# Half-loaded filters completed by a ScalarE copy, and a new order of the first DMA requests, in a fused spectral filter and two-layer kernel

**Profile.** How to read it: one execution, slowest core, us unless ns; L and a number is a source line. 1 busy time by engine, 2 the same in 40 slices (tenths; PEclk the granted TensorE clock), 3 DMA queues, 4 the chain that set the end, 5 groups by cost and what they waited for, 6 DMA issues and landing times.

```text
span 1082.7 us, 13578 instructions
## 1 busy us (share of the span) xinstructions
PE 1076.4 (99%) x4798; PEld 880.9 (81%) x4798; DVE 754.1 (70%) x941; ACT 756.9 (70%) x1141; POOL 326.7 (30%) x383
## 2 busy tenths in 40 slices
PE   8999999999999999999999999999999999999998
PEld 4666888888888888888888888888888888888887
DVE  6999676776766766676676766666675675666665
ACT  0455688888888898898888566566666666666654
POOL 4868411525615615615220220120121021020000
PEclk9999999999999999999999999999999999999999
DMA  9755200401401301302244401101101101100001
GB/s 285 237 182 184 96 1 2 142 27 49 147 27 55 141 28 65 136 23 76 108 161 148 143 1 39 39 1 39 39 1 39 39 1 38 39 1 1 39 1 39
DMA packets 34084, 77.29 MB, mean 71 GB/s; under 512 B 3936, under 2 KB 20320, under 8 KB 34016
## 3 DMA queue, kind: packets, MB, share of 16 engines
q1 hardware_dynamic: 28256, 67.07, 18.0%
q10 hardware_dynamic: 5760, 9.35, 2.6%
HBM read 46.36 MB, written 30.04 MB: 71 GB/s over the span
## 4 chain that ended last, share of the span: by engine, by line
PE 98%; DMA 1%; SPq 1%; issue 0%; ACT 0%
PE ps L506 47%; PE ps L495 14%; PE ps L497 14%; PE ps L496 14%; PE ps L459 3%; PE ps L427 2%; PE ps L435 2%; PE ps L444 1%; DMA x_ring<-x_dev 1%; PE ps L446 0%; PE ps L447 0%; SPq L315 0%; SPq L322 0%; PE ps L529 0%; PE ps L527 0%; PE ps L525 0%
## 5 line engine op out<-in xcount | busy, mean ns | idle before, releaser
L828 DVE TENSOR_TENSOR g_lo<-e,g_hi 128x502 fp32r<-128x502 f32 (+1 forms) x288 | 280.8, 1003 | 131.5 <-ACT g_hi L712 131.5
L495 PE MATMUL ps<-op_hi,w_hi 128*128 128x502 f32 x672 | 259.6, 386 | 0.0
L497 PE MATMUL ps<-op_lo,w_hi 128*128 128x502 f32 x672 | 259.0, 385 | 0.0
L496 PE MATMUL ps<-op_hi,w_lo 128*128 128x502 f32 x672 | 259.0, 385 | 0.0
L506 PE MATMUL ps<-g_lo,w_hi 128*128 128x502 f32 x764 | 232.7, 385 | 0.0
L506 PE MATMUL ps<-g_hi,w_lo 128*128 128x502 f32 x764 | 232.5, 385 | 0.0
L506 PE MATMUL ps<-g_hi,w_hi 128*128 128x502 f32 x764 | 232.5, 385 | 0.0
L921 POOL TENSOR_TENSOR op_lo<-op_raw,op_hi 128x1004 fp32r<-128x1004 f32 (+1 forms) x48 | 100.5, 2093 | 433.9 <-ACT op_hi L649 433.8
L506 PEld LDWEIGHTS ps<-g_lo,w_hi 128*128 128x128 f32 x764 | 143.2, 188 | 27.5 <-DVE g_lo L828 0.2
L506 PEld LDWEIGHTS ps<-g_hi,w_lo 128*128 128x128 f32 x764 | 143.3, 188 | 27.3
L506 PEld LDWEIGHTS ps<-g_hi,w_hi 128*128 128x128 f32 x764 | 143.3, 188 | 27.2
(11 more groups left out here) (79 smaller groups left out, 1183.9 us busy)
## 6 DMA issues: line engine op xcount, KB each, us to landing
w_parts<-w_out SPq DMA_DIRECT2D x16, 704.0 KB, 3.1
op_raw<-y SPq DMA_DIRECT2D x36, 251.0 KB, 3.7
x_ring<-x_dev SPq DMA_DIRECT2D x32, 192.0 KB, 5.1
y<-ystage SPq DMA_DIRECT2D x12, 502.0 KB, 3.1
w_hi<-w_parts SPq DMA_DIRECT2D x8, 704.0 KB, 4.0
w_lo<-w_parts SPq DMA_DIRECT2D x8, 704.0 KB, 5.4
out_dev<-ystage SPq DMA_DIRECT2D x11, 502.0 KB, 2.9
y<-ystage ACTq DMA_DIRECT2D x18, 235.0 KB, 2.4
```

The source lines that it names most:

```text
L495: pe.matmul(out, w_hi[p][:, cols], hi, start=start, stop=False, skip_group_check=True)
L496: pe.matmul(out, w_lo[p][:, cols], hi, start=False, stop=False, skip_group_check=True)
L497: pe.matmul(out, w_hi[p][:, cols], lo, start=False, stop=True, skip_group_check=True).then_inc(done, 1)
L828: return dve.tensor_tensor(g_lo[:, tiles, :], e[:, tiles, :], f32(g_hi[:, tiles, :]), ALU.subtract)
```

**Starting point.**

| | before |
|---|---|
| median of 3 runs (lowest to highest) | 1084.12 us (1083.33 to 1126.84) |
| profiled execution, its time | 1084.53 us |
| profiled execution, span of the trace | 1082.7 us |
| TensorE matmuls busy | 1076.4 us, 99% of the span |
| VectorE busy | 754.1 us, 70% |
| ScalarE busy | 756.9 us, 70% |
| GpSimd busy | 326.7 us, 30% |
| chain that ended last | PE 98%, DMA 1%, sync queue 1% |
| DMA share and rate in the first fortieth of the span (27 us) | 0.9 and 285 GB/s |
| the same in the second | 0.7 and 237 GB/s |
| mean granted TensorE clock | 1.000 of full speed |

**Computes.**

```python
# x: (2, 3008, 256); filt_r, filt_i: (1505, 256)
X = np.fft.rfft(x, axis=1)
Y = X * (filt_r + 1j * filt_i)[None]
x = np.fft.irfft(Y, n=3008, axis=1).reshape(6016, 256)
# first layer, w_in (256, 2048), w_out (2048, 256)
h = x @ w_in
x = np.where(h > 0, h, np.exp(np.minimum(h, 0)) - 1) @ w_out
# second layer, its own weights
h = x @ w_in2
out = (h * np.clip(h + 3, 0, 6) / 6) @ w_out2
```

**Patch.**

- Of the filters that stay in `f_kept`, numbers 1 to 7 are loaded into partitions 0 to 63 alone (192 KB in place of 384 KB each), and a new `copy_filter` on ScalarE copies the rows to partitions 64 to 127. Both GpSimd and VectorE wait for that copy. Filter 0 is loaded whole as before.
- The first input goes out as the first request of ScalarE's queue, ahead of the signs and filter 0; the second input takes the first one's place on the sync engine's queue, ahead of `BX`.
- Inside the loop over groups, the sync engine requests the input ahead of the filter.
- The first two weight loads of ScalarE's queue are tied to groups 2 and 5 instead of groups 1 and 2.
- The third of the three matmuls on zeros that TensorE does at the very start has 256 columns in place of 512.

```diff
--- before.py
+++ after.py
@@ -210,6 +210,7 @@
         x_loaded = [sem(f"x_loaded{k}") for k in range(XSLOTS)]
         f_kept_loaded = [sem(f"f_kept_loaded{k}") for k in range(GROUPS)]
         f_loaded = [sem(f"f_loaded{k}") for k in range(FSLOTS)]
+        f_copied = sem("f_copied")
         zeroed, pad_stored = sem("zeroed"), sem("pad_stored")
         a_done, x_done, r_done, i_done = sem("a_done"), sem("x_done"), sem("r_done"), sem("i_done")
         spec_ready, prod_ready, back_ready = sem("spec_ready"), sem("prod_ready"), sem("back_ready")
@@ -260,8 +261,10 @@
                        if filter_loaded_at(k) == k and ring_slot(k) == ring_slot(i))
 
         def wait_filter(eng, i):
-            if filter_loaded_at(i) < KEEP_END:
-                eng.wait_ge(f_kept_loaded[i % GROUPS], 16)
+            if filter_loaded_at(i) == 0:
+                eng.wait_ge(f_kept_loaded[0], 16)
+            elif filter_loaded_at(i) < KEEP_END:
+                eng.wait_ge(f_copied, filter_loaded_at(i))
             else:
                 eng.wait_ge(f_loaded[ring_slot(i)], 16 * ring_loads(i))
 
@@ -295,7 +298,7 @@
                 eng.wait_ge(y_stored[t], 16 * s)
 
         def load_step(p):
-            return p + 1 if p < 2 else w_step(p) - 3
+            return w_step(p) - 3
 
         def next_weights(s):
 
@@ -319,7 +322,7 @@
                 c, g = group_of(i)
                 dst = filt(i).rearrange("p a n -> p (a n)")
                 if i < KEEP_END:
-                    sp.dma_start(dst, f_dev[c // B, :, g]).then_inc(f_kept_loaded[i], 16)
+                    sp.dma_start(dst[0:64], f_dev[c // B, 0:64, g]).then_inc(f_kept_loaded[i], 16)
                 elif filter_loaded_at(i) == i:
                     if i >= KEEP_END + FSLOTS:
                         sp.wait_ge(prod_ready, i - FSLOTS + 1)
@@ -362,9 +365,8 @@
                              ystage[:, t].rearrange("p (o t) -> p o t", o=2)[:, :, 0:T]).then_inc(y_stored[t], 16)
 
             sp.dma_start(mat("A"), mats_dev[:, 0:P]).then_inc(mat_loaded["A"], 16)
-            load_x(0)
+            load_x(1)
             sp.dma_start(mat("BX"), mats_dev[:, P:2 * P]).then_inc(mat_loaded["BX"], 16)
-            load_x(1)
             load_x(2)
             sp.dma_start(mats[:, 2 * P:], mats_dev[:, 2 * P:]).then_inc(mat_loaded["back"], 16)
             load_f(1)
@@ -375,10 +377,10 @@
             sp.wait_ge(zeroed, 2)
             sp.dma_start(y0[:, :, TOK:].rearrange("o p t -> p o t"), pad_zero[:]).then_inc(pad_stored, 16)
             for i in range(NG):
+                if i and i + XSLOTS - 1 < NG:
+                    load_x(i + XSLOTS - 1)
                 if i + FSLOTS - 1 < NG:
                     load_f(i + FSLOTS - 1)
-                if i and i + XSLOTS - 1 < NG:
-                    load_x(i + XSLOTS - 1)
                 if i == FIRST_OP - 2:
                     sp.wait_ge(prod_ready, 3 * GROUPS)
                     load_xr(0)
@@ -461,9 +463,9 @@
                 last.then_inc(i_done, 1)
 
             pe.wait_ge(zeroed, 1)
-            for _ in range(3):
-                pe.matmul(ps[:, 0, :], back[:, 0, 0, :], back[:, 0, 0:4, :].rearrange("p j d -> p (j d)"),
-                          start=True, stop=True)
+            for cols in (4, 4, 2):
+                pe.matmul(ps[:, 0, 0:cols * P], back[:, 0, 0, :],
+                          back[:, 0, 0:cols, :].rearrange("p j d -> p (j d)"), start=True, stop=True)
             pe.wait_ge(mat_loaded["A"], 16)
             part_a(0)
             part_a(1)
@@ -636,6 +638,12 @@
                 act.copy(ps_swap[0:64], ps_x(i)[64:P])
                 act.copy(ps_swap[64:P], ps_x(i)[0:64]).then_inc(swap_ready, 1)
 
+            def copy_filter(k):
+
+                act.wait_ge(f_kept_loaded[k], 16)
+                rows = f_kept[:, k].rearrange("p a n -> p (a n)")
+                act.copy(rows[64:P], rows[0:64]).then_inc(f_copied, 1)
+
             def weight_hi(k):
                 act.wait_ge(w_sum, 4 * (k + 1))
                 act.copy(w_hi[k][:], w_raw[:, k % 2, P:12 * P]).then_inc(w_hi_done, 1)
@@ -680,10 +688,14 @@
                 else:
                     act.activation(dst, src, ACT.Relu, bias=3.0).then_inc(ready, 1)
 
+            act.dma_start(x_ring[0:AROWS, 0], x_dev[ORDER[0]][:, 0:GCOL]).then_inc(x_loaded[0], 16)
             act.dma_start(sign[:], sign_dev).then_inc(sign_loaded, 16)
             act.dma_start(f_kept[:, 0].rearrange("p a n -> p (a n)"),
                           f_dev[ORDER[0] // B, :, 0]).then_inc(f_kept_loaded[0], 16)
+            copy_filter(1)
             for i in range(NG + 1):
+                if i + 2 < KEEP_END:
+                    copy_filter(i + 2)
                 n = piece_at(i - 1)
                 if n is not None:
                     evac_piece(n)
```

**Effect.** The kernel needs nearly the same time, 0.39% more.

| | before | changed |
|---|---|---|
| median | 1084.21 us | 1088.6 us |
| lowest to highest of 6 runs | 1083.31 to 1126.84 | 1087.58 to 1130.05 |
| ratio to before, 95% interval | | 1.0039, 1.0029 to 1.005 |
| profiled execution, time and span | 1084.53 and 1082.7 us | 1089.44 and 1087.6 us |

The change makes the kernel 0.39% slower, some 4.2 us.

What follows compares the result with a forecast made beforehand. TensorE was taken to bound the kernel, busy for 99% of the span. From 1084.1 us, 1.3 us of later input waits and 0.3 us of earlier gain were subtracted, giving 1082.5 us, range 1080.9 to 1084.3.

Steps and rivals of the forecast that it cites:

- only TensorE's waits in the first 25 us count: Whole kernel: TensorE is busy 99% of the span; only its waits in the first 25 us can be given back.
- has little else to do: ScalarE during the seven new copies, 6 us in all: said to have little other work; they delay the sign multiplication.
- 1.3 us of waits for later inputs: First matmuls of three groups, from 14.48 to 21.29 us: 0.75, 0.46 and about 0.1 us lost, expected to go.
- 0.9 us ahead of them: Start, ahead of group 1: gain from shorter warm-up and second input (0.51 us late); filter 1 swallows most, 0.3 us counted.
- the shorter warm-up: Matmuls on zeros, ending at about 5.9 us: the shorter third one gives about 0.4 us to the first real matmul.
- takes 7 x 192 KB out: Stretch with DMA engines 0.9 busy: fewer bytes, inputs requested first and weights delayed should remove the 1.3 us.
- seven copies of 0.85 us: ScalarE: seven copies of 64x768 elements, estimated from a 64x384 copy of 0.45 us, 6 us in all.
- about 1.0 us more on the path of filter 1: Filter 1, before its sign multiplication: lands about 0.8 us earlier, copy with waits costs about 1.0 us; group 1 no earlier.
- The way to a slower time: Half-partition transfers take as long as whole ones: filter 1 ready 1.0 us later, inputs no sooner, about 1085.2 us; no separate chance.

**Why the prediction was wrong.**

**Main cause.** The changed kernel took 1088.6 us against 1084.21, because its first weights come so late that ScalarE, and behind it TensorE, waits for them in program order. In the traced execution TensorE lost 3.1 us near 40 us behind ScalarE, which waited until 38.31 us for GpSimd's sums of the second weight piece before it cast that piece (before: cast at 34.27 us, without a wait). With that cast alone put one group later in ScalarE's program (and GpSimd's low part with it), the kernel took 1086.21 us. Two parts of the change make the weights late. By the ratios they cost more together (3.9 thousandths) than one by one (0.9 and 1.5), though the intervals do not quite separate 3.9 from the sum. First, a filter transfer into partitions 0 to 63 occupies the DMA engines nearly as long as one into all 128, and the first weight request stands on ScalarE's queue behind copies that wait for those filters: it leaves at 16.43 us in place of 10.15, and GpSimd's first weight sum moves from 20.97 to 27.50 us. With the loads put into partitions 32 to 95, and twice the copying, the request leaves at 13.01 us, the sum is at 20.93, and the kernel took 1083.61 us; with whole loads and no copies it took 1085.58. Second, the weight requests are tied to later groups. Put back to the old groups alone, the kernel took 1085.38 us: the first sum was at 26.19 us and the second cast at 36.81. What hands the delay of the first piece on to the second is mainly GpSimd's own program (signs and low parts between the two); the second request, which stands behind the cast of the first piece, added 0.17 us in the changed kernel and 2.56 us in the one with whole loads.

**The path that sets the end.** Predicted: TensorE bounds the kernel, only TensorE's waits in the first 25 us count, and what is gained there shifts all that follows. That a shift is kept holds: TensorE was 4.80 us behind at the end of the transform, and the whole span is 4.9 us longer. But 0.7 us of that arose between 34 and 38 us, 3.1 us near 40 us and 1 us at the end of the transform, all behind ScalarE and GpSimd, of which the prediction said only that ScalarE "has little else to do". This is a step that failed: the path of the weights through ScalarE and GpSimd was put at nothing. It was not ScalarE's busy time that mattered, with copies at 4.89 of 5 us in the kernel that loads partitions 32 to 95 and no loss, but what stood behind a wait in its program.

**What is removed.** Predicted: 1.3 us of waits for later inputs, and 0.9 us ahead of them, 0.4 of that by the shorter warm-up. The 1.3 us went: TensorE was 0.86 us behind at the first group (matmul back at 11.26 against 10.40 us) and 0.46 us ahead at the fifth (22.44 against 22.90). The 0.9 us did not come. The first real matmul began at 5.88 us against 5.75, the third input held TensorE for 0.74 us, and filter 0, now requested behind the first input and the signs, came at 9.3 us instead of 5.6, so that the first products waited for it; the prediction had no term for filter 0. By 34 us the lead was gone too (34.04 against 34.09), when VectorE waited 1.52 us for a sign that stood behind the late weight sums on GpSimd. The reason given for the 1.3 us, "takes 7 x 192 KB out", was wrong: the bytes went, the time did not. With whole loads and the weights requested from 9.60 us on, at the old groups, the waits stayed (0.82 and 0.53 us); they were gone with whole loads and requests from 12.11 us on, and with half loads at the old groups, where the copies held the requests until 15.58 us. So it was the later weight requests, by their group or behind the copies, that ended them.

**What is added.** Predicted: seven copies of 0.85 us, and about 1.0 us more on the path of filter 1, which would still land 0.8 us earlier than before. The copies took 0.83 us each, as estimated. Filter 1 landed near 11.3 us instead of 10.0, though it was requested 0.5 us earlier. This is the step that failed first: half of the bytes was taken for half of the time. The 3 KB packets took a median of 241 ns against 134 (166 with whole loads and otherwise the same requests), and from 10 to 20 us the engines moved 193 to 195 GB/s instead of 325 to 331, with no more idle time. The Trainium skill, SBUF — State Buffer, section "Door 1: The DMA port swizzle", states that partitions 0 to 63 lie on only 8 of the 16 ports by which DMA transfers reach SBUF, and by its table 32 to 95 lie on all 16. The runs agree: moving the 64 rows to 32 to 95 brought 286 to 315 GB/s. Filter 1's own delay cost TensorE nothing more: the second group was 0.85 us behind, as the first was by filter 0.

**The way to a slower time.** The prediction named this mechanism, a transfer into half of the partitions as long as a whole one, and gave it 1085.2 us. The mechanism was right, and its price was too low by 3.4 us: it counted the delay of filters and inputs only, and left out that the weights share those DMA engines and that their requests, sums and casts form a chain through two engines in program order. The half loads with copies cost 2.4 thousandths (about 2.6 us) with the moved requests (1088.6 against 1085.58 us) and 0.3 with the old ones (1085.38 against 1084.81), where the error is as large.

**What stays open.** How much of the loss is the lower clock was not separated by a run. In the traced execution, of 1089.44 us, it is about 1.7 us by the rows. But of the five executions that the ratio uses, only this one and one of 1088.47 us had a mean granted clock of 0.998; the three others had 1.000 and still took 1087.58 to 1088.72 us. So most of the loss comes without it, and where those three lose it no trace shows. The last microsecond, at the end of the transform, was read from the trace only. Why the warm-up and the new order alone did not gain (1084.81 us) was not taken apart.

**What to carry to other kernels.**

Count a transfer in the time that it holds the DMA engines, not in bytes: 64 partitions can cost nearly as much as 128, and which 64 they are decides. When work or a wait is put on an engine that also requests transfers, list what stands behind it in that engine's program, and follow the last of those on to who needs its data. Two delays that meet in such a chain need not add (0.9 and 1.5 thousandths alone, 3.9 together here), so undo each part by itself and both together before one is blamed.

**What the runs showed of the hardware.**

- With transfers of 64 rows of 3 KB into partitions 0 to 63 among the others, the busy DMA engines moved 193 to 195 GB/s from 10 to 20 us, into 32 to 95 286 to 315, and with whole ones of 128 rows 290 to 291 in the same order of requests and 325 to 331 in the kernel before.
- A ScalarE copy of 768 fp32 columns from one set of partitions to another took 0.83 us, with 64 partitions as with 32.
- After a stall that left TensorE busy for 0.91 of 2 us, its granted clock averaged 0.61 and 0.53 over the next two stretches of 2 us; ten matmuls that take 1.25 us took 2.26. In the kernel with the second cast one group later the clock stayed at 1.00.
- ScalarE's transfer requests left while its own copy still ran (16.43 us, the copy from 16.42 to 17.25; with whole loads 25.05 us, the cast from 25.05 to 26.42): in these rows a request waited for what stands ahead of it to start, not to end.
